# Attention in front of two expert layers: heads taken in pairs and in plain float32

## The chip, the cores and the metric

One core of a Trainium2 chip runs the whole program in one launch. The metric is the device time in microseconds from the first to the last instruction of the program; the kernel before has a median of 1220.96 us over 3 runs (1218.38 to 1221.47).

## The reference

```python
def _attn_ref(q, k, v, n_sink, window):          # q, k, v: 4 x 8 x 768 x 64
    scores = scale * np.matmul(q, k.transpose(0, 1, 3, 2))
    keep = is_sink | in_window                    # keys 0..3, and the 128 keys up to the query
    scores = np.where(keep, scores, -1e9)
    scores = scores - np.max(scores, axis=-1, keepdims=True)
    a = np.exp(scores)
    a = a / (np.sum(a, axis=-1, keepdims=True) + 1e-09)
    return np.matmul(a, v)

x = attn_out.transpose(0, 2, 1, 3).reshape(3072, 512)
x = _moe_ref(x, ...)     # gate, argmax over 8 experts, relu(x @ w1[e]) @ w2[e], times the gate
return _moe2_ref(x, ...) # h = x @ w_in (2048); g = h * clip(h + 3, 0, 6) / 6; g @ w_out
```

All inputs and outputs are float32. There are 32 heads of 768 queries, 64 wide.

## The kernel before, in words

The program has four stages: attention of 32 heads into `x_all`, gating and sorting of the 3072 rows by expert, the expert layer in tiles of 256 rows, and the dense layer in tiles of 512 rows. The change is in the attention alone. Each engine has its own instruction stream, written out by hand, and semaphores tie them.

A head has 6 units, one for each block of 128 queries. A unit needs the keys of its own block, of the block before, and the 4 sink keys, so its scores are 260 columns wide (128 for the first unit). Per unit:

- TensorE `score`: two matmuls in the rounded float32 form (`float32r`). q and k are split in a high and a low part. `q_hl` holds the low part of q on partitions 0 to 63 and the high part on 64 to 127, `k_hi` the high part of k twice, and `k_lo` the low part, so all 128 rows of the array are used for a depth of 64. Lines L1290 and L1291.
- VectorE `mask_min` (L859) adds the mask, scales by -1/8 and takes the row minimum in the same instruction.
- ScalarE `exp` (L660) takes the exponential and the row sum, which costs an instruction more to read the accumulator.
- TensorE `turn`: transposes of the probabilities, one block of 128 keys each (L1305, L1307, L1308). The probabilities of the sinks of four units are packed by ScalarE into 16 columns and transposed once per head (L1302).
- ScalarE `high` (L669) evacuates the transposed block from PSUM as float16, scaled by 2^14; VectorE `low` (L847) evacuates what is left of it. GpSimd can't read PSUM.
- TensorE `values` (L1325): v is split into three bfloat16 parts, and five half-precision matmuls of 64 columns per key block add up in PSUM. The sinks are one plain float32 matmul per head, 16 rows deep and 256 columns wide (L1331).
- VectorE `invert` (L872, L876) and `normalize` (L881) per head: denominators, reciprocals, product into `x_all`.

The splits of q, k and v are done on the way, for the head after or the one after that: VectorE `high_k` (L838), `high_q` (L841) and `first_v` (L868), GpSimd `low_k` (L542), `low_q` (L546), `rest_v` (L553) and `third_v` (L557), ScalarE `second_v` (L674). TensorE starts the first score of a head after `low_k` and `low_q` of it (`kq_low`).

Three score banks and three banks of transposes turn over from unit to unit, the two output banks from head to head. The streams run heads in a loop, two to a turn. SyncE issues the loads of q and k (each head is loaded twice, to both halves of the partitions), of v, of the sink rows (four small transfers a head), and a transfer of 512 KB of zeros a head that clears the rows of `x_sorted` and `y_sorted`. After the last head all engines wait for `normalized`, and SyncE stores x (L453).

GpSimd builds the constants (`ident`, `mask` and others) at the start and counts them in `consts`.

Of the kernel before, what the change touches and what calls it, by code (L numbers as in the profile page):

```python
# [13 lines left out]
P = 128  # L14
# [3 lines left out]
P_SCALE = 2.0 ** 14  # L18


def attention_to_experts_program(nc, qk_t, v, sinks, window, modality, w_gate, bias, w1, w2, w_in, w_out, out):
# [6 lines left out]
    WIDE = P + SINKS + P  # L28
    NB = N // S
# [19 lines left out]
    with ctx:  # L49
# [60 lines left out]
        qk_raw = sf("qk_raw", [P, 2, QK])  # L110
        q_raw, k_raw = qk_raw[:, :, 0:S], qk_raw[:, :, S:QK]
        v_raw = sf("v_raw", [P, 2, BLOCKS, D])
        q_hl = sf("q_hl", [P, 2, S], F32R)
        k_hi = sf("k_hi", [P, 2, KEXT], F32R)
        k_lo = sf("k_lo", [P, 2, KEXT], F32R)
        v1 = sf("v1", [P, 2, BLOCKS, D], BF16)
        v2 = sf("v2", [P, 2, BLOCKS, D], BF16)
        v3 = sf("v3", [P, 2, BLOCKS, D], BF16)
        v_rest = sf("v_rest", [P, BLOCKS, D])
        v_band = sf("v_band", [4 * SINKS, 2, 4, D])  # L120
        s_neg = sf("s_neg", [P, 3, WIDE])
        s_min = sf("s_min", [P, 2, BLOCKS])
        probs = sf("probs", [P, 2, BLOCKS, WIDE])
        p_sum = sf("p_sum", [P, 2, BLOCKS])
        p_rec = sf("p_rec", [P, 2, BLOCKS])
        p_den = sf("p_den", [P, BLOCKS])
        p_sink = sf("p_sink", [P, 2, 16])
        pt_hi = sf("pt_hi", [P, BLOCKS, 2 * P], FP16)
        pt_lo = sf("pt_lo", [P, BLOCKS, 2 * P], FP16)
        sink_t = sf("sink_t", [16, P])  # L130
# [80 lines left out]
        bank = [psum(f"bank{i}", [P, 512]) for i in range(8)]  # L211
        s_bank, pt_bank, o_bank = bank[0:3], bank[3:6], bank[6:8]
        sink_bank = pt_bank[2][0:16, 2 * P:3 * P]


        kq_loaded = [sem("kq_loaded0"), sem("kq_loaded1")]
        v_loaded = [sem("v_loaded0"), sem("v_loaded1")]
        band_loaded = [sem("band_loaded0"), sem("band_loaded1")]
        kq_high = sem("kq_high")
        kq_low = sem("kq_low")  # L220
        v_split = sem("v_split")
        v_first = sem("v_first")
        v_left = sem("v_left")
        v_second = sem("v_second")
        scores = sem("scores")
        unit_open = sem("unit_open")
# [3 lines left out]
        pt_high = sem("pt_high")  # L230
        pt_low = sem("pt_low")
        sink_packed = sem("sink_packed")
        sink_turned = sem("sink_turned")
        sink_copied = sem("sink_copied")
        pv_done = sem("pv_done")
        head_out = sem("head_out")
        den_ready = sem("den_ready")
        rec_ready = sem("rec_ready")
        normalized = sem("normalized")
# [80 lines left out]
        CONSTS = 3  # L320
        W2_BY_DVE = 2
        X_FILLS = (SLOTS + TE) // TE
        assert HEADS - 4 == X_FILLS + ETILES + 1 - N // TE
        FILLS = X_FILLS + ETILES + 1 - N // TE

        def pairs(eng, first, last, body):

            with eng.Fori(first // 2, last // 2) as i:
                body(2 * i, 0, i)
                body(2 * i + 1, 1, i)  # L330


# [29 lines left out]
        def _(sp):  # L362
            def load_kq(n, p, free):
                if free:
                    sp.wait_ge(kq_low, 2 * (n - 1))
                for half in range(2):
                    sp.dma_start(qk_raw[half * D:(half + 1) * D, p, :], qk_t[n, :, :]).then_inc(kq_loaded[p], 16)

            def load_v(n, p, free):
                if free:  # L370
                    sp.wait_ge(v_split, n - 1)
                sp.dma_start(v_raw[:, p], v[n, :, :, :]).then_inc(v_loaded[p], 16)

            def load_band(n, p, free):
                if free:
                    sp.wait_ge(head_out, n - 1)
                for c in range(BLOCKS - 2):
                    sp.dma_start(v_band[SINKS * c:SINKS * (c + 1), p, c, :], v[n, 0:SINKS, 0, :]).then_inc(band_loaded[p], 16)
# [4 lines left out]
            load_kq(0, 0, False)  # L383
            load_kq(1, 1, False)
            load_v(0, 0, False)
            load_v(1, 1, False)
# [9 lines left out]
            def head(n, p, i):  # L396
                load_v(n, p, True)
                load_kq(n + 2, p, True)
                load_band(n, p, True)

            def head_and_x(n, p, i):
                head(n, p, i)
                zero_rows(x_rows, n - 2)

            def head_and_y(n, p, i):
                head(n, p, i)
                zero_rows(y_rows, n - 2 - X_FILLS + N // TE)
# [9 lines left out]
            with sp.If(fits == 1):  # L417
                sp.wait_ge(consts, CONSTS)
                load_band(0, 0, False)
                load_band(1, 1, False)  # L420
                load_kq(2, 0, True)
                load_kq(3, 1, True)
                pairs(sp, 2, 2 + X_FILLS, head_and_x)
                pairs(sp, 2 + X_FILLS, HEADS - 2, head_and_y)
                for n in (HEADS - 2, HEADS - 1):
                    load_v(n, n % 2, True)
                    load_band(n, n % 2, True)
            with sp.If(fits == 0):
                for q in range(2):
                    sp.wait_ge(kq_loaded[q], 32)  # L430
                    sp.wait_ge(v_loaded[q], 16)
                sp.wait_ge(consts, CONSTS)
                for r in range(FILLS):
                    zero_rows(*((x_rows, r) if r < X_FILLS else (y_rows, r - X_FILLS + N // TE)))
                each_head(sp, all_keys_head)
# [60 lines left out]
        def _(pool):  # L496
# [21 lines left out]
            link(nc.gpsimd.memset(v_band[:], 0.0))  # L518
# [19 lines left out]
            link(last)  # L538

            def low_k(n, p):  # L540
                pool.wait_ge(kq_high, 2 * n + 1)
                nc.gpsimd.tensor_tensor(k_lo[:, p], k_raw[:, p], k_hi[:, p], ALU.subtract).then_inc(kq_low, 1)  # L542

            def low_q(n, p):
                pool.wait_ge(kq_high, 2 * n + 2)
                nc.gpsimd.tensor_tensor(q_hl[0:D, p], q_raw[0:D, p], q_hl[0:D, p], ALU.subtract).then_inc(kq_low, 1)  # L546

            def rest_v(n, p, free):

                pool.wait_ge(v_first, n + 1)  # L550
                if free:
                    pool.wait_ge(v_split, n)
                nc.gpsimd.tensor_tensor(v_rest[:], v_raw[:, p], v1[:, p], ALU.subtract).then_inc(v_left, 1)  # L553

            def third_v(n, p):
                pool.wait_ge(v_second, n + 1)
                nc.gpsimd.tensor_tensor(v3[:, p], v_rest[:], v2[:, p], ALU.subtract).then_inc(v_split, 1)  # L557

            def band_attention():
                pool.wait_ge(kq_low, 2)  # L560
                low_k(1, 1)
                low_q(1, 1)

                def head(n, p, i, keys=True):
                    rest_v(n, p, True)
                    low_q(n + 1, 1 - p)
                    third_v(n, p)
                    if keys:
                        low_k(n + 2, p)

                rest_v(0, 0, False)
                third_v(0, 0)
                low_k(2, 0)
                head(1, 1, 0)
                pairs(pool, 2, HEADS - 2, head)
                head(HEADS - 2, 0, HEADS // 2 - 1, False)
                rest_v(HEADS - 1, 1, True)
                third_v(HEADS - 1, 1)
# [9 lines left out]
            with pool.If(fits == 0):  # L588
                for q in range(2):
                    pool.wait_ge(kq_loaded[q], 32)  # L590
                    pool.wait_ge(v_loaded[q], 16)
                pool.wait_ge(kq_high, 4)
                pool.wait_ge(kq_low, 2)
                all_keys()
# [57 lines left out]
        def _(act):  # L652
            def exp(n, p, u, free):
                g = n * BLOCKS + u
                w = P if u == 0 else WIDE
                act.wait_ge(masked, g + 1)
                if free and u == 0:
                    act.wait_ge(turned, (n - 1) * BLOCKS)
                    act.wait_ge(den_ready, n - 1)
                nc.scalar.activation(probs[:, p, u, 0:w], s_neg[:, u % 3, 0:w], ACT.Exp, bias=s_min[:, p, u:u + 1],  # L660
                                     scale=-1.0, accum_out=p_sum[:, p, u:u + 1]).then_inc(exp_done, 1)

            def high(m, u):
                g = m * BLOCKS + u
                w = P if u == 0 else 2 * P
                act.wait_ge(turned, g + 1)
                if not (isinstance(m, int) and m == 0):
                    act.wait_ge(pv_done, g - BLOCKS + 1)
                nc.scalar.activation(pt_hi[:, u, 0:w], pt_bank[u % 3][:, 0:w], ACT.Copy,  # L669
                                     scale=P_SCALE).then_inc(pt_high, 1)  # L670

# [4 lines left out]
            def pack_sinks(m, p, free):  # L676
                act.wait_ge(exp_done, (m + 1) * BLOCKS)
                if free:
                    act.wait_ge(sink_turned, m)
# [912 lines left out]
```

## Time and profile before

| | us |
|---|---|
| median of 3 runs | 1220.96 |
| profiled execution | 1220.35 |
| its span, first to last instruction | 1218.6 |
| attention, last normalization begins | 264.16 |

| stretch, us | TensorE busy | VectorE | ScalarE | GpSimd |
|---|---|---|---|---|
| 27 to 119 | 73.03 | 90.31 | 68.70 | 65.06 |
| 119 to 242 | 97.36 | 120.32 | 90.04 | 85.93 |
| 119.0 to 134.4 (two heads) | 11.98 | 15.15 | 11.43 | 10.88 |

Busy time of an engine in a stretch is the time in which it has an instruction under way. Matmuls overlap each other in the records: each record holds its way through the array too, so the distance between two starts tells the pace and not the length of one.

### The profile page before, as it was taken

The numbers are of one execution on the slowest core, as the hardware profiler recorded it, in microseconds if no ns is written. First come the engines' busy times: TensorE is split into PE (matmuls) and PEld (weight loads), VectorE is DVE, ScalarE is ACT, GpSimd is POOL, SyncE is SP. The second block draws the span as 40 slices with busy tenths as digits, with TensorE's granted clock in tenths as the row PEclk, the third lists the DMA queues.
The fourth block names the chain that finished last, engine by engine and source line by source line (L and its number), as shares of the span: only waits on it lengthen the run. The fifth ranks groups of instructions, "written<-read, shape, count | busy, mean of one in ns | idle before, by whom it ended". The sixth has DMA issues, their size and how long they took to land.

```text
span 1218.6 us, 23043 instructions
## 1 busy us (share of the span) xinstructions
PE 1096.9 (90%) x7298; PEld 930.8 (76%) x7299; DVE 559.2 (46%) x1358; ACT 456.2 (37%) x1170; POOL 277.7 (23%) x243
## 2 busy tenths in 40 slices
PE   4777787786489999999995999999999999999998
PEld 3666676664479989888985788888888888888886
DVE  5999999987612222322243633322322322322222
ACT  3777767773311213311152543222222222222222
POOL 5777767730730001200032322100100100000000
PEclk9999989998689999999998999999999999999999
DMA  6777777733885111421112101200200200000000
GB/s 133 200 197 197 200 200 198 196 118 110 326 344 187 34 65 39 172 69 34 34 34 86 35 1 35 70 1 1 69 1 1 69 0 0 34 0 4 31 1 35
DMA packets 47958, 108.50 MB, mean 89 GB/s; under 512 B 8880, under 2 KB 12976, under 8 KB 47408
## 3 DMA queue, kind: packets, MB, share of 16 engines
q1 hardware_dynamic: 43920, 94.90, 25.5%
q0 software_dynamic: 4000, 13.11, 3.2%
q8 instruction: 22, 0.36, 0.1%
q14 instruction: 16, 0.13, 0.0%
HBM read 67.09 MB, written 40.89 MB: 89 GB/s over the span
## 4 chain that ended last, share of the span: by engine, by line
PE 70%; POOL 11%; issue 9%; DVE 3%; DMA 2%; ACT 2%; SPq 1%; POOLq 1%; DVEq 0%; ACTq 0%
PE bank L1533 20%; PE bank L1519 20%; PE bank L1468 13%; PE bank L1481 12%; POOL q_hl L546 4%; POOL v_rest L553 2%; POOL k_lo L542 2%; POOL v L557 2%; DMA w_raw<-in_w 1%; PE bank L1506 1%; PE bank L1456 1%; PE bank L1420 1%; DVE g_lo L1257 1%; DVE g L1254 1%; ACT relu L807 1%
## 5 line engine op out<-in xcount | busy, mean ns | idle before, releaser
L1254 DVE SCALAR_TENSOR_TENSOR g<-relu,bank 128x512 f32<-128x512 f32 x96 | 66.1, 689 | 285.9 <-ACT relu L807 285.9
L807 ACT ACTIVATE relu<-bank,three 128x512 f32<-128x512 f32 x96 | 66.2, 689 | 293.9 <-PE bank L1519 293.9
L1533 PE MATMUL bank<-w_out_hi,g_hi 128*128 128x512 f32 x384 | 152.7, 398 | 2.9 <-DVE g_lo L1257 2.9
L1519 PE MATMUL bank<-yt_hi,w_in_hi 128*128 128x512 f32 x384 | 149.5, 389 | 1.5 <-DVE yt_lo L1236 1.5
L1533 PE MATMUL bank<-w_out_lo,g_hi 128*128 128x512 f32 x384 | 149.8, 390 | 0.0
L1533 PE MATMUL bank<-w_out_hi,g_lo 128*128 128x512 f32 x384 | 149.6, 390 | 0.0
L1519 PE MATMUL bank<-yt_hi,w_in_lo 128*128 128x512 f32 x384 | 149.5, 389 | 0.0
L1519 PE MATMUL bank<-yt_lo,w_in_hi 128*128 128x512 f32 x384 | 149.4, 389 | 0.0
L1206 DVE SCALAR_TENSOR_TENSOR h_lo<-bank,h_hi 128x256 fp32r<-128x256 f32 x112 | 47.4, 424 | 214.8 <-ACT h_hi L773 214.8
L1468 PE MATMUL bank<-xe_hi,w_hi 128*128 128x256 f32 x448 | 129.0, 288 | 6.2 <-DVE xe_lo L1188 4.2
L1290 PE MATMUL bank<-k_hi,q_hl 128*128 128x260 f32 (+1 forms) x192 | 72.7, 379 | 64.3 <-POOL q_hl L546 42.0
L1468 PE MATMUL bank<-xe_hi,w_lo 128*128 128x256 f32 x448 | 127.9, 285 | 0.0
L1468 PE MATMUL bank<-xe_lo,w_hi 128*128 128x256 f32 x448 | 127.9, 285 | 0.0
L773 ACT ACTIVATE h_hi<-bank 128x256 fp32r<-128x256 f32 x112 | 43.0, 384 | 210.7 <-PE bank L1468 210.7
L660 ACT ACTIVATE probs<-s_neg,s_min 128x260 f32<-128x260 f32 (+1 forms) x192 | 94.3, 491 | 61.8 <-DVE s_min L859 59.7
L1290 PEld LDWEIGHTS bank<-k_hi,q_hl 128*128 128x128 f32 x192 | 38.0, 198 | 81.7 <-issue 45.1
L1468 PEld LDWEIGHTS bank<-xe_hi,w_hi 128*128 128x128 f32 x448 | 86.7, 194 | 15.8 <-issue 12.0
L1257 DVE TENSOR_TENSOR g_lo<-g,g_hi 128x512 fp32r<-128x512 f32 x96 | 66.5, 693 | 66.0 <-ACT g_hi L811 66.0
L615 POOL TENSOR_TENSOR w_lo<-w_raw,w_hi 128x512 fp32r<-128x512 f32 x22 | 28.8, 1323 | 273.5 <-ACT w_hi L753 273.4
L1468 PEld LDWEIGHTS bank<-xe_lo,w_hi 128*128 128x128 f32 x448 | 86.9, 194 | 3.3
L1533 PEld LDWEIGHTS bank<-w_out_hi,g_hi 128*128 128x128 f32 x384 | 72.1, 188 | 21.9 <-DVE g_lo L1257 5.9
L1481 PE MATMUL bank<-w_hi,h_hi 128*128 128x512 f32 x208 | 84.4, 406 | 4.4 <-POOL w_lo L615 3.4
(202 smaller groups left out, 2396.1 us busy)
## 6 DMA issues: line engine op xcount, KB each, us to landing
qk_raw<-in_qk_t SPq DMA_DIRECT2D x64, 389.0 KB, 5.1
w_raw<-in_w SPq DMA_DIRECT2D x24, 512.0 KB, 13.1
x_sorted<-zeros SPq DMA_DIRECT2D x20, 512.0 KB, 3.1
xe<-x_sorted SPq DMA_DIRECT2D x14, 512.0 KB, 4.0
y_sorted<-ye SPq DMA_DIRECT2D x14, 512.0 KB, 3.0
v_raw<-in_v SPq DMA_DIRECT2D x32, 192.0 KB, 2.9
x_plain<-x_all SPq DMA_DIRECT2D x4, 1536.0 KB, 13.0
out_y<-od SPq DMA_DIRECT2D x6, 1024.0 KB, 4.3
```

The costliest lines, as they stand in the source:

```text
L546: nc.gpsimd.tensor_tensor(q_hl[0:D, p], q_raw[0:D, p], q_hl[0:D, p], ALU.subtract).then_inc(kq_low, 1)
L660: nc.scalar.activation(probs[:, p, u, 0:w], s_neg[:, u % 3, 0:w], ACT.Exp, bias=s_min[:, p, u:u + 1], scale=-1.0, accum_out=p_sum[:, p, u: ...
L773: nc.scalar.activation(h_hi[:, j % 2, :], bank[j % 2][:, 0:TE], ACT.Relu).then_inc(h_high, 1)
L807: nc.scalar.activation(relu3[:, j % 2, :], bank[j % 2][:], ACT.Relu, bias=three[:]).then_inc(f_relu, 1)
L1206: nc.vector.scalar_tensor_tensor(h_lo[:, j % 2, :], bank[j % 2][:, 0:TE], 0.0, h_hi[:, j % 2, :], ALU.max, ALU.subtract).then_inc(h_low_re ...
L1254: nc.vector.scalar_tensor_tensor(g6[:, j % 2, :], relu3[:, j % 2, :], 6.0, bank[j % 2][:], ALU.min, ALU.mult).then_inc(g6_ready, 1)
L1257: nc.vector.tensor_tensor(g_lo[:, j % 2, :], g6[:, j % 2, :], g_hi[:, j % 2, :], ALU.subtract).then_inc(g_low_ready, 1)
L1290: nc.tensor.matmul(dst, lhs, k_hi[:, p, lo:lo + w], start=True, stop=False)
L1468: last = nc.tensor.matmul(bank[j % 2][:, 0:TE], w[:, c, j * P:(j + 1) * P], x[:, c, :], start=n == 0, stop=n == 3 * KC - 1)
L1481: last = nc.tensor.matmul(bank[4 + r][:], h[:, j % 2, r * P:(r + 1) * P], w[:, j, :], start=j == 0 and n == 0, stop=j == J1 - 1 and n == 2)
L1519: last = nc.tensor.matmul(bank[j % 2][:], w[:, c, j * P:(j + 1) * P], y[:, p, c, :], start=n == 0, stop=n == 3 * KC - 1)
L1533: last = nc.tensor.matmul(bank[4 + r][:], g[:, j % 2, r * P:(r + 1) * P], w[:, j, :], start=j == 0 and n == 0, stop=j == J2 - 1 and n == 2)
```

## The change

Heads are taken two at a time: head 2i on partitions 0 to 63 and head 2i+1 on 64 to 127, straight from `qk_raw`, with no split of q, k or v. Every score is one plain float32 matmul of 64 rows, every value product one plain float32 matmul of 65 columns against `v_one`, which is v with a column of ones; so the denominators come from TensorE, and the exps no longer take sums. Transposed probabilities of both heads of a unit fill one PSUM bank (4 blocks of 128) and are evacuated once as float32: units 1, 2, 4 and 5 by ScalarE, units 0 and 3 by VectorE. The transposed sinks ride with the evacuation of unit 0 of the next pair. Loops are written out. The sink rows of all heads are loaded once, into `v_band`, over a form that VectorE spreads ahead of its first mask. GpSimd packs the sinks and copies v into `v_one`. A pair is loaded once, by one transfer for q and k and one for v, three deep for q and k.

The core of the diff, shortened:

```diff
-        qk_raw = sf("qk_raw", [P, 2, QK])
+        qk_raw = sf("qk_raw", [P, 3, QK])
+        v_one = sf("v_one", [P, 2, 2, BLOCKS, DV])            # DV = D + 1
+        v_band = sf("v_band", [64, PAIRS, SUNK, DV])          # PAIRS = 16, SUNK = 4
+        p_sink = sf("p_sink", [P, 2, 4, 32])
+        pt = sf("pt", [P, BLOCKS, 4 * P])
+        s_bank, pt_bank, o_bank = bank[0:4], bank[4:6], bank[6:8]
+        BY_DVE = (0, 3)
# SyncE
+            def load_pair(i):
+                if i >= 3:
+                    sp.wait_ge(scores, 2 * BLOCKS * (i - 2))
+                sp.dma_start(qk_raw[:, i % 3, :], qk_t[2 * i:2 * i + 2, :, :].rearrange("n d s -> (n d) s")
+                             ).then_inc(kq_loaded[i % 3], 16)
...
+                for i in range(PAIRS - 2):
+                    for r in range(2 * i, 2 * i + 2):
+                        fill(r)
+                    load_v(i + 2)
+                    if i + 3 < PAIRS:
+                        load_pair(i + 3)
# GpSimd: constants, then
+            nc.gpsimd.memset(v_one[:], 1.0)
+            nc.gpsimd.memset(p_sink[:], 0.0)
+            link(nc.gpsimd.memset(band_form[:], 0.0))
...
+            def with_ones(i):
+                pool.wait_ge(v_loaded[i % 2], 16 * (i // 2 + 1))
+                if i >= 2:
+                    pool.wait_ge(pv_done, (i - 1) * BLOCKS)
+                nc.gpsimd.tensor_copy(v_one[:, i % 2, :, :, 0:D], v_raw[:, i % 2]).then_inc(v_ready, 1)
+            def pack_sinks(i):
+                pool.wait_ge(exp_done, 2 * (i + 1) * BLOCKS)
+                if i >= 2:
+                    pool.wait_ge(turned, (i - 1) * BLOCKS + 1)
+                nc.gpsimd.tensor_copy(p_sink[:, i % 2, 0:2, 0:SROWS].rearrange("p a (u s) -> p a u s", s=SINKS),
+                                      probs[:, :, 2:BLOCKS, P:STEP]).then_inc(sink_packed, 1)
# ScalarE
+            def exp(t):
...
+                for a in range(2):
+                    act.wait_ge(masked, 2 * t + a + 1)
+                    nc.scalar.activation(probs[:, a, u, 0:w], s_neg[:, t % 3, a, 0:w], ACT.Exp,
+                                         bias=s_min[:, i % 2, u, a:a + 1], scale=-1.0).then_inc(exp_done, 1)
+            def copy_turned(t):
...
+                nc.scalar.copy(pt[:, u, :], pt_bank[t % 2][:]).then_inc(copied_act, 1)
+            def band_attention():
+                for t in range(UNITS + 1):
+                    if t < UNITS:
+                        exp(t)
+                    if t > 0 and (t - 1) % BLOCKS in BY_ACT:
+                        copy_turned(t - 1)
# VectorE
+            nc.vector.tensor_copy(v_band[:], band_form[:].unsqueeze(1).broadcast_to([64, PAIRS, SUNK, DV])
+                                  ).then_inc(band_blank, 1)
+                for t in range(UNITS + 5):
+                    if t < UNITS:
+                        mask_min(t)                  # both heads of the unit
+                    i, u = t // BLOCKS, t % BLOCKS
+                    if u == 2:
+                        copy_first(i)                # pt[:, 0], with the sinks of pair i - 1
+                    elif u == 4 and i >= 1:
+                        normalize(i - 1)             # both heads, 768 columns
+                    elif u == 5 and t < UNITS:
+                        copy_third(i)
# TensorE
+            def score(t):
...
+                if t >= 2:
+                    pe.wait_ge(masked, 2 * (t - 1))
+                for a in range(2):
+                    rows = slice(a * D, (a + 1) * D)
+                    nc.tensor.matmul(s_bank[2 * (t % 2) + a][:, 0:w], qk_raw[rows, i % 3, u * P:(u + 1) * P],
+                                     qk_raw[rows, i % 3, S + lo:S + lo + w], start=True, stop=True).then_inc(scores, 1)
+            def values(t):
...
+                for a in range(2):
+                    dst = o_bank[a][:, u * DV:(u + 1) * DV]
+                    for kb in ((0,) if u == 0 else (u - 1, u)):
+                        last = nc.tensor.matmul(dst, pt[:, u, n * P:(n + 1) * P], v_one[:, i % 2, a, kb, :],
+                                                start=u == 0, stop=False, skip_group_check=True)
+                        n += 1
+            def band_attention():
+                for t in range(-2, UNITS + 3):
+                    i, u = t // BLOCKS, t % BLOCKS
+                    if t + 2 < UNITS:
+                        score(t + 2)
+                    if 0 <= t <= UNITS:
+                        turn(t)                      # waits for the copy of unit t - 2 and both exps of t
+                    if u == 2 and i >= 1:
+                        sink_values(i - 1)           # 2 calls, 16 rows deep, 260 columns
+                    elif u >= 4 and 0 <= t < UNITS:
+                        values(t + u - 8)
+                        values(t + u - 7)
+                    elif u == 0 and i >= 1:
+                        values(t - 2)
+                        values(t - 1)
```

## Rows read from the trace of the kernel before

**Rows 1.** The page's busy time, share and instructions by engine.
```profile
PE 1096.9 (90%) x7298; PEld 930.8 (76%) x7299; DVE 559.2 (46%) x1358; ACT 456.2 (37%) x1170; POOL 277.7 (23%) x243
```
**Rows 2.** Stretches: us, busy per engine (count), granted clock, DMA share, GB/s.
```profile
119.00:134.40 15.40, 11.98 (x164) 10.42 (x162) 15.15 (x48) 11.43 (x43) 10.88 (x9) 1.00 0.71 197
```
**Rows 3.** Waits of 119 to 134.4 us: in total, times, longest.
```profile
PE bank L1290 <- POOL q_hl L546: 3.0, 2, 1.5
```
**Rows 4.** Groups of 119 to 134.4 us: busy, mean ns, idle before.
```profile
L841 DVE CAST q_hl<-qk_raw 128x768 fp32r<-128x768 f32 x2 | 2.7, 1346 | 0.0
L881 DVE TENSOR_TENSOR x_all<-bank,p_rec 128x384 f32 x2 | 1.1, 546 | 0.0
```
**Rows 5.** Timeline of the start: start us, us, engine, line.
```profile
0.87 0.96 POOL L506 MEMSET zeros<- 128x1024 f32 x1
6.37 0.13 POOL L537 MEMSET mask<- 128x4 f32 x2
8.49 0.55 DVE L841 CAST q_hl<-qk_raw 128x768 fp32r<-128x768 f32 x1
...
14.47 0.28 DVE L859 CUSTOM_DVE_ANT_0 s_neg<-bank,mask 128x128 f32<-128x128 f32 x1
14.68 0.42 DVE L859 CUSTOM_DVE_ANT_0 s_neg<-bank,mask 128x260 f32<-128x260 f32 x1
15.03 0.42 DVE L859 CUSTOM_DVE_ANT_0 s_neg<-bank,mask 128x260 f32<-128x260 f32 x1
...
25.18 0.32 PEld L1290 LDWEIGHTS bank<-k_hi,q_hl 128*128 128x128 f32 x1
```
**Rows 6.** Timeline of the end of the attention.
```profile
264.16 0.56 DVE L881 TENSOR_TENSOR x_all<-bank,p_rec 128x384 f32<-128x384 f32 x1 [1.25 <-PE bank L1331]
264.75 0.39 SPq L453 DMA_DIRECT2D x_plain<-x_all  x1
```
**Rows 7.** Groups by shape, 0 to 400 us.
```profile
L660 ACT ACTIVATE probs<-s_neg,s_min 128x260 f32<-128x260 f32 x160 | 81.8, 511 | 54.7 <-DVE s_min L859 52.6
L660 ACT ACTIVATE probs<-s_neg,s_min 128x128 f32<-128x128 f32 x32 | 12.5, 390 | 7.1 <-DVE s_min L859 7.1
L1216 DVE COPY ye<-bank 128x512 f32<-128x512 f32 x2 | 1.4, 691 | 2.8 <-PE bank L1481 2.8
L787 ACT COPY ye<-bank 128x512 f32<-128x512 f32 x2 | 1.2, 587 | 4.4 <-PE bank L1481 4.4
```
**Rows 8.** TensorE: timeline at 60 and 286 us, line L1331 (min/median/max), chain.
```profile
60.43 0.13 PEld L1325 LDWEIGHTS bank<-v,pt_lo 128*128 128x128 f16 x2
60.60 0.29 PEld L1331 LDWEIGHTS bank<-v_band,sink_t 16*128 16x128 f32 x2
61.23 0.19 PEld L1290 LDWEIGHTS bank<-k_hi,q_hl 128*128 128x128 f32 x1 [0.33 <-DVE s_min L859]
...
61.58 0.14 PEld L1308 LDWEIGHTS bank<-ident,probs 128*128 128x128 f32 x1
61.69 0.24 PEld L1325 LDWEIGHTS bank<-v,pt_hi 128*128 128x128 f16 x3
...
61.91 0.19 PEld L1290 LDWEIGHTS bank<-k_hi,q_hl 128*128 128x128 f32 x1
...
60.61 0.69 PE L1331 MATMUL bank<-v_band,sink_t 16*128 16x256 f32 x2
...
L1331 PEld LDWEIGHTS bank<-v_band,sink_t x64: 181/184/328, 29.8 to 263.5; 16*128 16x128 f32 x64
L1331 PE MATMUL bank<-v_band,sink_t x64: 373/478/792, 29.8 to 263.7; 16*128 16x256 f32 x64
...
286.12 0.32 PEld L1409 LDWEIGHTS bank<-ident,logits_t 16*128 16x128 f32 x4 [0.46 <-ACT logits_t L732]
...
346.55 1.43 PE bank L1468 x12
347.98 1.39 PE bank L1481 x6
```

More of the change, by code:

```diff
@@ L318, in attention_to_experts_program @@
         o_stored = sem("o_stored")
-        CONSTS = 3
+        CONSTS = 5
+        BY_DVE = (0, 3)
+        BY_ACT = tuple(u for u in range(BLOCKS) if u not in BY_DVE)
         W2_BY_DVE = 2
         X_FILLS = (SLOTS + TE) // TE
-        assert HEADS - 4 == X_FILLS + ETILES + 1 - N // TE
         FILLS = X_FILLS + ETILES + 1 - N // TE
[L326 to L330, printed above, removed]
         def plan_at(eng, row, k, lo, hi):
@@ L433, in _ @@
                 for r in range(FILLS):
[L434 removed]
+                    fill(r)
                 each_head(sp, all_keys_head)
@@ L555, in third_v @@
-            def third_v(n, p):
-                pool.wait_ge(v_second, n + 1)
-                nc.gpsimd.tensor_tensor(v3[:, p], v_rest[:], v2[:, p], ALU.subtract).then_inc(v_split, 1)
-            def band_attention():
[L560 to L578, printed above, removed]
+            halves = [band_form[32 * a:32 * a + 32, :, D] for a in range(2)]
@@ L663, in high @@
[L663 to L670, printed above, removed]
-            def second_v(n, p):
-                act.wait_ge(v_left, n + 1)
-                nc.scalar.copy(v2[:, p], v_rest[:]).then_inc(v_second, 1)
@@ L689, in head @@
-            def head(n, p, i, free=True):
-                for u in range(BLOCKS):
-                    exp(n, p, u, free)
-                    if u == 0:
-                        pack_sinks(n - 1, 1 - p, not (isinstance(n, int) and n < 3))
-                    if u == 2:
-                        sink(n - 1, not (isinstance(n, int) and n == 1))
-                    if u < 3:
-                        high(n - 1, u + 3)
-                    else:
-                        high(n, u - 3)
-                    if u == 3:
-                        second_v(n, p)
@@ new lines, in sink_values @@
+            def sink_values(i):
+                pe.wait_ge(copied_dve, len(BY_DVE) * (i + 1) + 1)
+                if i == 0:
+                    pe.wait_ge(band_loaded, 16 * 2 * SUNK)
+                for a in range(2):
+                    rows = slice(32 * a, 32 * a + SROWS)
+                    last = nc.tensor.matmul(o_bank[a][:, 2 * DV:BLOCKS * DV], pt[rows, 0, 2 * P:3 * P],
+                                            v_band[rows, i].rearrange("p u d -> p (u d)"),
+                                            start=False, stop=True, skip_group_check=True)
+                last.then_inc(pair_summed, 1)
```

424 lines of the change are left out of this document (136 added, 288 removed).

## The prediction

> **What bounds the kernel now.** I read the page's busy shares and its slices first, to see in which part the change lies: TensorE is busy 90% of the span [rows 1], but the lines changed all belong to the attention, which fills only the first 265 of 1218.6 us. There the second view, the stretches, says something else [rows 2]: between 119.0 and 134.4 us, two heads long, VectorE is busy 15.15 of 15.40 us, TensorE 11.98, ScalarE 11.43, GpSimd 10.88. A head takes 7.7 us, and VectorE has no air in it. The waits of the same stretch name its partner: TensorE's first score of a head waits 1.5 us for `q_hl` L546 on GpSimd, and that is the only long wait it has [rows 3]. The groups of the stretch say where the time goes [rows 4]: the rounded copy of q takes VectorE 1.35 us, though the first of the program, made while GpSimd is idle, takes 0.55 us [rows 5]. So what bounds a head is the ring of splits between VectorE and GpSimd, with TensorE close behind: it would need only some 12 us for two heads.
>
> The end of the stage is the normalization at 264.16 us, and the first store of x leaves at 264.75 [rows 6]. All behind it is unchanged and starts from there, so a microsecond saved before is a microsecond of the whole.
>
> **What the change takes away.** All splits of q, k and v, on three engines; the second half of each evacuation; the accumulator reads of the exps. VectorE keeps, for a pair of heads: 12 mask-and-min, of which in sequence one of 260 columns takes about 0.35 us (10) and one of 128 about 0.21 (2), 3.9 us; the copies of 384 and 512 columns from PSUM, by the rows of 0.55 and 0.69 us at those sizes, 1.25; the normalization, 768 columns in one, estimated at 0.95 from 0.55 for 384, with two small ones ahead of it that I put at 0.2 each, 1.35. Together 6.5 us [rows 4, 5, 7]. ScalarE: 10 exps of 260 at 0.51, two of 128 at 0.39, four copies of 512 at 0.59: 8.2 us at the most [rows 7]. GpSimd has two copies. The two engines that set the pace with 15.4 us are down to about half of that, in an order with two to three units between producer and consumer. What is late next is TensorE.
>
> **What TensorE then costs.** Its rows [rows 8]:
> - A plain float32 matmul goes as two passes, each with its own weight load: L1331 shows 64 records for 32 calls. Its two loads begin 0.107 us apart (0.29 less one of 0.184), its matmuls 0.32 apart (0.69 less the last, 0.373); 0.32 less the first load leaves 0.213 us a pass of 256 columns, 0.83 ns a column. So 260 columns cost 0.216 a pass, 128 cost 0.107, 65 cost 0.054.
> - Entering and leaving a matmul of few rows costs more: the last half-precision load starts at about 60.46 and the next thing could follow at 60.50, but L1331's load starts at 60.60; L1331 ends its passes at 60.60 + 0.107 + 0.427 = 61.13 and the next load starts at 61.23. That is 0.10 on either side, and a load of 0.107 with nothing to hide it.
> - Where the row count stays, loads are hidden: in the expert stage 12 matmuls of 256 columns take 1.43 us and 6 of 512 take 1.39, each with a load of its own: 0.119 and 0.232. 256 more columns are worth 0.113, so the matmul of 256 fills its 0.119 alone, with the load of the next beside it.
> - Transposes follow each other at 0.11 (61.58, 61.69); I take 0.107, 128 columns at the rate above. The half-precision values that end at 61.91 go five in 0.22 us.
>
> For a pair, now: transposes 23 x 0.107 = 2.46. Values: 22 calls of 65 columns, 44 passes; streaming (0.054) is less than a load (0.107), so the load sets the pitch, between 0.107 and 0.119, I take 0.112: 4.93. Switching from 128 rows to 64 and back in each of 6 steps: 6 x (0.10 + 0.107 + 0.10 + 0.03 for the first transposed load) = 2.0. Scores: five steps of two heads, 260 columns, and one of 128. Sinks: two calls of 16 rows and 260 columns with their own entry.
>
> The scores are where the sum is open. The two heads lie on rows 0 to 63 and 64 to 127 and write different banks; nothing in the trace shows two matmuls on different rows. Either they run one behind the other, four passes, 0.864 a step, as the two passes of L1331 do on the same rows, or the first pass of the second head runs beside the second pass of the first, three passes, 0.648. Two passes (0.432) would need the matmuls out of order. I take three: what keeps L1331's passes apart is that both need the same rows, and here only neighbours in the queue share them. Scores: 5 x 0.648 + 3 x 0.107 = 3.56; sinks likewise 0.10 + 0.107 + 3 x 0.216 = 0.85. With 0.2 for waits handed over late: 2.46 + 4.93 + 2.0 + 3.56 + 0.85 + 0.2 = 14.0 us a pair, against 15.4. With four passes each the scores are 4.75, sinks 1.07: 15.4 us.
>
> The Trainium skill (TensorE: Matmul & The Clock Gate, Part 3, "The mechanism") says that matmuls on different row groups start some 4 ns apart and run together, while matmuls stay in program order; no run so far shows it here. By that the step is the three passes.
>
> **Beginning and end.** GpSimd must fill `v_one` (1560 columns, 1.4 us by 0.96 for 1024) [rows 5], `p_sink` and `band_form`, with four selects and two hand-overs more, about 2.4 us together; the constants were ready near 6.5 us, now near 8.9. VectorE then copies 4160 columns into `v_band` ahead of its first mask: 3.0 us at the rate of the early cast (0.55 for 768), 2.2 to 4.4 as bounds. First mask at 11.9 instead of 14.47 [rows 5]. A pair's q and k are as many bytes as one head's two loads were before, and come 16 times instead of 32, so they are not late. From the first mask: one unit's latency (about 1.5), TensorE slow at first as before, where a load of L1290 still takes 0.32 us at 25 us, not 0.19 (1.5), 16 pairs, and after the last sink one normalization (1.4) and some slack (0.5). End = 11.9 + 4.9 + 16 x 14.0 = 240.8 instead of 264.7: 24 us less. The stall-free cover of VectorE and ScalarE: the shortest steps are of 1.4 us on TensorE, and there ScalarE needs 1.0 + 0.6; it catches up in the three steps with values (3.2 us each).
>
> Against the profiled execution's 1220.35 us that gives 1196.5, and 1197 against the median of 1220.96 (0.6 higher). A difference under 0.3%, 3.7 us, can't be told from none.
>
> **Rivals.**
> 1. The two heads' scores run one after the other: 15.4 a pair, end at 11.9 + 4.9 + 246 = 263, 1219 us, no change to be measured. For it: the one float32 matmul in the trace shows its passes in sequence. Against: same rows there. Small terms decide within it: 0.2 us a pair more or less is 3 us.
> 2. Full overlap, two passes: 5 x 0.216 + 0.107 + 0.216 = 1.4 less, 12.6 a pair, 22 us further: 1175. Against it: nothing in the trace shows matmuls of one engine overtaking.
> 3. The other side: a weight load is not hidden under the matmul before it when the matmul is this short. Then a pass of values costs 0.107 + 0.054 = 0.161, 44 of them 7.1 instead of 4.9, 16.2 a pair, end at 276, 1232 us; with rival 1 on top, 1254. It decides from 1.5 us a pair, 0.034 a pass. For it: four L1409 with 16 columns have their loads 0.06 apart (0.32 less one of 0.14, in three), which both readings allow. Against: the expert rows hide a load of this very size, and the half-precision values with loads and matmuls alike short go at 0.044.
>  The Trainium skill (same page, Part 3, "What overlaps and what doesn't") says that loads overlap matmuls in flight only where the row group differs. By it this rival would be the forecast; the trace disagrees, since 0.119 a matmul of 256 columns on all 128 rows has no room for a load [rows 8].
> 4. It doesn't do what it says: an evacuation or the chain score, mask, exp, turn becomes the bound, or the unrolled code is fetched late. ScalarE's 8.2 us leaves 5.8 free, so a loss beyond a microsecond a pair (1213 us) is unlikely.
>
> **Chances.** Forecast 0.56 (1188 to 1208), rival 1 0.22 (1213 to 1226), rival 2 0.07, rival 3 0.09, rival 4 0.06. Faster by over 0.3% (below 1217.3): forecast, rival 2, 0.35 of rival 1, most of 4: 0.75. Same: half of rival 1 and a little of 4: 0.13. Slower: 0.12. The range for 8 in 10 reaches from between the forecast and rival 2 to the end of rival 1: 1183 to 1226.
>
> **What would show it.** Between two pairs' first transposes the profile should show 14.0 us; TensorE's waits near zero in the middle of the stage, VectorE busy under 60%. Score matmuls of the second head starting about 0.22 after those of the first (0.43: rival 1). Loads of values 0.11 apart (0.16: rival 3). First mask near 12 us; x stored near 241. It is wrong if TensorE waits in each step for ScalarE's copies or exps, or if the stage's end doesn't carry through to the whole.

## The result: 1169.14 us, and where the 51 us went

The changed kernel takes 1169.14 us (median of 4 runs, 1167.79 to 1170.21) beside 1220.06 (median of 4) for the kernel before: a ratio of 0.9583, interval 0.9565 to 0.9600. The way was right, the size was not: 51 us were gained where 24 had been forecast, and the range went down to 1183 only.

The page of the kernel after: busy times, granted clock by slices, and the chain that ended last.

```profile
PE 1099.3 (94%) x6226; PEld 912.5 (78%) x6227; DVE 426.1 (36%) x1054; ACT 386.0 (33%) x754; POOL 127.2 (11%) x155
PEclk9999999966999999999998999999999999999999
PE 89%; DVE 3%; DMA 2%; ACT 2%; POOL 1%; issue 1%; POOLq 0%; SPq 0%; DVEq 0%; ACTq 0%
```

Against [rows 1] TensorE's busy time over the whole program is the same within 3 us, while VectorE lost 133 us, ScalarE 70 and GpSimd 150. The counterpart of [rows 2] is this stretch of the attention after (us, busy of TensorE, its loads, VectorE, ScalarE, GpSimd, granted clock, DMA share, GB/s):

```profile
40.00:200.00 160.00, 160.00 (x1227) 123.06 (x1224) 86.21 (x375) 89.72 (x207) 13.26 (x26) 1.00 0.50 155
```

TensorE has no gap in 160 us, and VectorE is busy 54% where it was 98%. The wait of [rows 3] has no successor in the middle of the stage. What is left of waits from 40 to 180 us is mostly the other engines waiting for TensorE; the third row, TensorE's own loads, is 0.3 us once a pair and lies beside matmuls that are still running (in total, times, longest):

```profile
DVE s_neg L771 <- PE banks L1167: 60.6, 46, 2.2
ACT pt L639 <- PE banks L1186: 32.2, 23, 1.9
PEld banks L1167 <- DVE s_min L771: 4.1, 12, 0.3
```

The timeline of the start and the end of the stage, for [rows 5, 6]:

```profile
9.02 2.32 DVE L824 COPY v_band<-band_form 64x4160 f32<-64x4160 f32 x1 [2.53 <-POOL band_form L524]
...
11.27 0.28 DVE L771 CUSTOM_DVE_ANT_0 s_neg<-banks,mask 128x128 f32<-128x128 f32 x1
...
212.53 0.96 DVE L800 TENSOR_TENSOR x_all<-banks,p_rec 128x768 f32<-128x768 f32 x1
213.58 6.34 SPq L430 DMA_DIRECT2D x_plain<-x_all  x4
```

The store of x leaves at 213.58 us in place of 264.75 [rows 6]: 51.2 us, which is the whole gain within 0.3 us.

The pace, from TensorE's timeline, and line L1167 in two slices of 0.1 us, at the beginning and in the middle of the batch that starts at 104.77:

```profile
104.77 0.71 PE L1167 MATMUL banks<-qk_raw 64*128 64x260 f32 x4
105.41 0.66 PE L1186 MATMUL banks<-ident,probs 128*128 128x128 f32 x4
...
109.42 1.90 PE L1205 MATMUL banks<-v_one,pt 128*128 128x65 f32 x16
111.25 0.71 PE L1167 MATMUL banks<-qk_raw 64*128 64x260 f32 x4
...
116.55 0.71 PE L1216 MATMUL banks<-v_band,pt 16*128 16x260 f32 x4
117.19 0.71 PE L1167 MATMUL banks<-qk_raw 64*128 64x260 f32 x4
...
L1167 PE MATMUL banks<-qk_raw x2: 483/483/483, 104.8 to 104.8; 64*128 64x260 f32 x2
...
L1167 PE MATMUL banks<-qk_raw x2: 379/379/379, 105.1 to 105.1; 64*128 64x260 f32 x2
```

104.77 and 117.19 are the same place in two pairs: 12.42 us a pair, where 14.0 were predicted and 15.4 stood before. A batch is the two scores of a unit, one of each head; it takes 0.64 us to the first transpose. Two passes start together and two more start together 0.32 later: both heads run both of their passes side by side. The prediction's sign for its own case was a second head that starts 0.22 us behind the first; in the trace's records the two are less than 0.01 us apart. The sinks do the same, 0.64 from 116.55 to 117.19, about as much as one sink matmul took alone in [rows 8].

### The profile page after: what moved, and what is told of

It is laid out like the page before. It is cut to its first block, busy times and chain, and to the rows that moved or that the text cites. A ratio compares the mean times of both kernels' runs of the same rounds, so it can differ in the third digit from the quotient of the medians.

```text
span 1167.6 us, 17935 instructions
## 1 busy us (share of the span) xinstructions
PE 1099.3 (94%) x6226; PEld 912.5 (78%) x6227; DVE 426.1 (36%) x1054; ACT 386.0 (33%) x754; POOL 127.2 (11%) x155
## 4 chain that ended last, share of the span: by engine, by line
PE 89%; DVE 3%; DMA 2%; ACT 2%; POOL 1%; issue 1%; POOLq 0%; SPq 0%; DVEq 0%; ACTq 0%
PE banks L1405 21%; PE banks L1391 21%; PE banks L1340 13%; PE banks L1353 12%; PE banks L1205 7%; PE banks L1167 5%; PE banks L1186 5%; DMA w_raw<-in_w 2%; PE banks L1292 1%; PE banks L1328 1%; PE banks L1378 1%; PE banks L1216 1%; DVE g_lo L1134 1%; DVE g L1131 1%; ACT relu L737 1%
## 5 line engine op out<-in xcount | busy, mean ns | idle before, releaser
L1405 PE MATMUL banks<-w_out_hi,g_hi 128*128 128x512 f32 x384 | 152.7, 398 | 2.9 <-DVE g_lo L1134 2.9
L1391 PE MATMUL banks<-yt_hi,w_in_hi 128*128 128x512 f32 x384 | 149.5, 389 | 1.5 <-DVE yt_lo L1113 1.5
L1405 PE MATMUL banks<-w_out_lo,g_hi 128*128 128x512 f32 x384 | 149.8, 390 | 0.0
L1405 PE MATMUL banks<-w_out_hi,g_lo 128*128 128x512 f32 x384 | 149.7, 390 | 0.0
L1391 PE MATMUL banks<-yt_hi,w_in_lo 128*128 128x512 f32 x384 | 149.5, 389 | 0.0
L1391 PE MATMUL banks<-yt_lo,w_in_hi 128*128 128x512 f32 x384 | 149.4, 389 | 0.0
L1340 PE MATMUL banks<-xe_hi,w_hi 128*128 128x256 f32 x448 | 128.8, 287 | 6.2 <-DVE xe_lo L1065 4.3
L1340 PE MATMUL banks<-xe_lo,w_hi 128*128 128x256 f32 x448 | 127.7, 285 | 0.0
L1340 PE MATMUL banks<-xe_hi,w_lo 128*128 128x256 f32 x448 | 127.6, 285 | 0.0
L1340 PEld LDWEIGHTS banks<-xe_lo,w_hi 128*128 128x128 f32 x448 | 86.6, 193 | 3.4
```

Source lines behind the costliest of these rows:

```text
L1340: last = nc.tensor.matmul(bank[j % 2][:, 0:TE], w[:, c, j * P:(j + 1) * P], x[:, c, :], start=n == 0, stop=n == 3 * KC - 1)
L1391: last = nc.tensor.matmul(bank[j % 2][:], w[:, c, j * P:(j + 1) * P], y[:, p, c, :], start=n == 0, stop=n == 3 * KC - 1)
L1405: last = nc.tensor.matmul(bank[4 + r][:], g[:, j % 2, r * P:(r + 1) * P], w[:, j, :], start=j == 0 and n == 0, stop=j == J2 - 1 and n == 2)
```

## The experiments

**What the overlap of the heads is worth.** Both heads' scores on the same rows:

```diff
-                    rows = slice(a * D, (a + 1) * D)
+                    rows = slice(0, D)
```

> The changed kernel with both score matmuls of a unit on rows 0 to 63, so that the scores of the second head are taken from the first head's q and k; everything else as it was. Theory A, the two heads run beside each other because their rows differ: on the same rows the four passes follow each other, a batch of two scores (load of the first to load of the next transpose) goes from 0.64 to 1.07 us, 5 x 0.432 + 0.213 = 2.4 us a pair, 16 pairs 38 us: 1207 us. Theory B, a float32 matmul of 64 rows is simply faster than its two passes (both passes at once in the idle half of the array): nothing changes, 1169 us.

Measured: 1409.56 us (1408.42 to 1409.72). Neither theory: 240 us more, not 38. The stretch and the loads of one batch in that kernel:

```profile
40.00:200.00 160.00, 160.00 (x552) 121.66 (x552) 43.46 (x169) 43.41 (x94) 6.25 (x12) 1.00 0.27 85
...
104.16 1.36 PEld L1167 LDWEIGHTS banks<-qk_raw 64*128 64x128 f32 x4 [0.66 <-issue]
106.19 0.72 PEld L1186 LDWEIGHTS banks<-ident,probs 128*128 128x128 f32 x4 [0.66 <-issue]
```

TensorE is busy all the time and does half as much: four transposes' loads take 0.72 us where they take 0.42 at full pace. It is the lower of the two levels of its clock, 1.2 GHz, though the clock column says 1.00. The column is made from records of the clock's changes, and the first such record of this run lies at 458.9 us, a rise to full speed; ahead of the first record the column reads 1.00 whatever the clock is. The kernel after has its first record, also a rise, at 17.6 us, the kernel before at 27.8, and there too the pace is low until then (a batch of 1.17 us at 15.81, a load of 0.32 us at 25.18 [rows 5]). The matmuls around 458.9 us bear the reading out, four transposes of the stage behind the attention in each row:

```profile
456.89 1.05 PE L1292 MATMUL banks<-ident,x_all 128*128 128x128 f32 x4
459.63 0.60 PE L1292 MATMUL banks<-ident,x_all 128*128 128x128 f32 x4
```

So the clock never rose in the whole attention, and rose 5 us into the stage behind it. The batch itself (2.03 us at this level) can be set against the changed kernel's own slow start, where it was 1.17: 0.86 more, two passes of 0.43. So the passes do queue on the same rows, but the price at full pace was still missing. The same edit in one unit of six gives it:

```diff
+                    rows = slice(0, D) if u == 1 else slice(a * D, (a + 1) * D)
```

> The changed kernel with both score matmuls on rows 0 to 63 in one of the six units only (that unit's second head is scored from the first head's q and k). With same rows in all units TensorE stayed at half pace through the whole attention, so that run could not give the price of the overlap at full pace. Theory A, matmuls on the same rows queue: that unit's batch goes from 0.64 to 1.07 us, 16 x 0.43 = 7 us more than the changed kernel: 1176 us, at full pace. Theory B, no overlap of rows is at work: 1169.

Measured: 1176.26 us (1176.02 to 1178.95), 6.8 above the 1169.47 of the changed kernel on the same chip. Theory A. Its loads at that unit:

```profile
111.52 0.73 PEld L1167 LDWEIGHTS banks<-qk_raw 64*128 64x128 f32 x4
112.59 0.42 PEld L1186 LDWEIGHTS banks<-ident,probs 128*128 128x128 f32 x4 [0.34 <-issue]
```

The first transpose comes 1.07 us behind the first load in place of 0.64. The same in three units of six (`u in (1, 2, 3)`), to see whether the pace breaks:

> The changed kernel with both score matmuls on rows 0 to 63 in units 1, 2 and 3 of six (their second head is scored from the first head's q and k). With one unit so, TensorE kept its full pace and lost 7 us; with all six it stayed at half pace through the attention and lost 240 us. Theory A, the queue on the same rows is all that is paid here and the pace holds: 3 x 16 x 0.43 = 21 us more than the changed kernel, 1190 us. Theory B, the pace falls in part of the attention, where the transposes then lie 0.21 us apart in place of 0.11: well over 1200 us.

Measured: 1190.69 us (1190.18 to 1192.43), ratio 0.9751. Theory A: 21 us more, full pace. The stretch:

```profile
40.00:200.00 160.00, 160.00 (x1110) 124.24 (x1108) 77.82 (x335) 81.35 (x187) 12.23 (x23) 1.00 0.53 165
```

By these two runs, all scores at that price and at full pace would cost 38 us, and the sinks queued as well another 7: an estimate of 1214 us for this kernel with the heads one behind the other, where the prediction's first rival had 1219.

The changed kernel once more, as the measure for these:

> The changed kernel itself, to be compared on one chip with the next: 1169 us; its ratio to the kernel before 0.958.

Measured: 1169.47 us (1168.54 to 1170.47), ratio 0.9573.

**Whether the load sets the pace of the values.** The second key block of a product with 33 of its 65 columns:

```diff
+                        lo = D // 2 if kb == u and u > 0 else 0
-                        last = nc.tensor.matmul(dst, pt[:, u, n * P:(n + 1) * P], v_one[:, i % 2, a, kb, :],
+                        last = nc.tensor.matmul(dst[:, lo:], pt[:, u, n * P:(n + 1) * P], v_one[:, i % 2, a, kb, lo:],
```

> The changed kernel with the second key block of each value product multiplied with 33 of its 65 columns (the other 32 columns of that block are left out). Theory A, the weight load sets the pace of the values (0.114 us a pass with 65 columns, 0.054 of which is streaming): no difference, 1169 within 2 us, the passes stay 0.11 apart. Theory B, load and streaming follow each other: 20 of 44 passes a pair lose 32 columns at 0.83 ns, 0.53 us a pair, 8.5 us: 1160.5 us.

Measured: 1169.92 us (1167.49 to 1171.23), ratio 0.9569 (0.9556 to 0.9582). Theory A. TensorE's timeline:

```profile
107.83 1.87 PE L1206 MATMUL banks<-v_one,pt 128*128 128x65 f32 x16
109.63 0.71 PE L1167 MATMUL banks<-qk_raw 64*128 64x260 f32 x4
```

16 passes take 1.80 us, 1.83 in the changed kernel: nearly half of them streaming half as long saves next to nothing. The streaming lies under the loads.

**Whether the split of the evacuation matters.** All but unit 0 by ScalarE:

```diff
-        BY_DVE = (0, 3)
+        BY_DVE = (0,)
```

(and VectorE's `copy_third` left out)

> The changed kernel with the evacuation of unit 3 moved from VectorE to ScalarE: five to one in place of four to two. Theory A, TensorE alone bounds the pair of 12.4 us and ScalarE (8.2 us of work a pair, 8.8 then) has a step or more of slack everywhere: within 2 us of 1169. Theory B, the split is what keeps TensorE from waiting (the transposes of unit 5 need the copy of unit 3): TensorE waits some 0.3 to 0.6 us a pair, 1174 to 1179 us.

Measured: 1169.72 us (1166.96 to 1170.08), ratio 0.9558 (0.9545 to 0.9572). Theory A. From 40 to 180 us:

```profile
40.00:180.00 140.00, 140.00 (x1068) 107.26 (x1069) 68.67 (x317) 85.17 (x192) 12.29 (x23) 1.00 0.57 178
```

TensorE has no gap with five to one either, so the choice of four to two bought no time: which engine evacuates unit 3 is off the path.

**What held the kernel before.** GpSimd's subtractions for q and k on 8 columns from the third head on:

```diff
-                nc.gpsimd.tensor_tensor(k_lo[:, p], k_raw[:, p], k_hi[:, p], ALU.subtract).then_inc(kq_low, 1)
+                w = KEXT if isinstance(n, int) and n < 2 else 8
+                nc.gpsimd.tensor_tensor(k_lo[:, p, 0:w], k_raw[:, p, 0:w], k_hi[:, p, 0:w], ALU.subtract).then_inc(kq_low, 1)
```

(and `low_q` likewise)

> The kernel before with GpSimd's two subtractions for q and k done on 8 columns only from the third head on (the rest of the low parts is left out). It weighs the first step of the prediction. Theory A, VectorE and GpSimd hold each other up and set the pace of a head: the casts L841 and L838 fall from 1.35 and 1.23 to 0.55 and 0.57 us, VectorE's 15.15 us for two heads become 12.2, TensorE's own work is about 12, so 12.3 us for two heads in place of 15.4, 50 us less: 1171 us. Theory B, something else sets it (the transfers at 196 GB/s, or the order of the waits): under 10 us less.

Measured: 1196.06 us (1195.26 to 1196.47), 27 us less than the kernel before on the same chip (1222.80): the way of theory A, half its size. The stretch, the two casts (groups of 40 to 180 us), and what GpSimd does beside the slow one:

```profile
119.00:133.00 14.00, 12.77 (x172) 10.74 (x168) 13.74 (x49) 10.97 (x43) 4.57 (x9) 1.00 0.84 225
...
L840 DVE CAST k_hi<-qk_raw 128x788 fp32r<-128x788 f32 x20 | 24.6, 1228 | 0.0
L843 DVE CAST q_hl<-qk_raw 128x768 fp32r<-128x768 f32 x20 | 10.9, 544 | 0.0
...
125.16 0.92 POOL L559 TENSOR_TENSOR v<-v_rest,v 128x384 bf16<-128x384 f32 x1 [1.90 <-ACT v L676]
...
125.27 1.23 DVE L840 CAST k_hi<-qk_raw 128x788 fp32r<-128x788 f32 x1
```

The cast of q is fast again; the cast of k is issued 0.11 us behind another GpSimd operation, the one for v, and ends 0.42 after it. The trace of the kernel before has both: from 40 to 240 us each cast of q meets the subtraction for k (L542) and ends 0.42 us after it, and all casts of k but one meet L557 and end 0.43 after it. GpSimd's operations are no longer for it: L557, beside the cast, takes 0.92 us, as L553 does, also 384 columns and without one of these casts. So the next kernel cuts the two operations for v to one block of six as well:

```diff
+                w = BLOCKS if isinstance(n, int) and n < 2 else 1
+                nc.gpsimd.tensor_tensor(v3[:, p, 0:w], v_rest[:, 0:w], v2[:, p, 0:w], ALU.subtract).then_inc(v_split, 1)
```

(and `rest_v` likewise)

> As before_light_pool, and GpSimd's two subtractions for v as well on one block of six only (the rest is left out). In that run the cast of q fell to 0.54 us, the cast of k stayed at 1.23 beside GpSimd's L557 for v, and the kernel lost 27 us in place of 50. Theory A, a VectorE cast is slow when it meets a GpSimd operation: the cast of k falls too, to 0.57 to 0.8 us, VectorE's 13.8 us for two heads become 12.5 to 13.0, 13 to 20 us less than 1196: 1176 to 1183 us. Theory B, the cast of k is slow by itself there: 1196 us.

Measured: 1170.17 us (1169.84 to 1170.54), beside 1221.29 for the kernel before on that chip, and 6 us better than theory A allowed. Its stretch and its casts:

```profile
119.00:200.00 81.00, 80.35 (x1083) 70.47 (x1083) 79.34 (x324) 73.47 (x281) 13.22 (x54) 1.00 0.89 250
...
L842 DVE CAST k_hi<-qk_raw 128x788 fp32r<-128x788 f32 x23 | 14.2, 617 | 0.0
L845 DVE CAST q_hl<-qk_raw 128x768 fp32r<-128x768 f32 x23 | 12.5, 545 | 0.0
```

Both casts are fast, and TensorE and VectorE are both full. The old plan, once GpSimd is out of VectorE's way, takes as long as the changed kernel; the change gets there without leaving work out. The casts alone are worth 0.80 and 0.61 us a head by these rows, an estimate of 42 us over the 30 heads that were lightened. The lighter kernels also shorten what TensorE waited for in [rows 3], and the runs don't part the two.

**Fewer changes between 64 and 128 rows.** TensorE takes two units at a time (the other streams are moved by one unit to fit):

```diff
-                for t in range(-2, UNITS + 3):
+                for t in range(-2, UNITS + 3, 2):
                     i, u = t // BLOCKS, t % BLOCKS
-                    if t + 2 < UNITS:
-                        score(t + 2)
-                    if 0 <= t <= UNITS:
-                        turn(t)
+                    for s in (t + 2, t + 3):
+                        if s < UNITS:
+                            score(s)
+                    for s in (t, t + 1):
+                        if 0 <= s <= UNITS:
+                            turn(s)
                     if u == 2 and i >= 1:
                         sink_values(i - 1)
-                    elif u >= 4 and 0 <= t < UNITS:
-                        values(t + u - 8)
-                        values(t + u - 7)
+                    elif u == 4 and 0 <= t < UNITS:
+                        for s in range(t - 4, t):
+                            values(s)
...
```

> The changed kernel with TensorE taking two units at a time: scores of t+2 and t+3, then transposes of t and t+1, then sinks or values; the other engines' orders moved to fit (ScalarE copies a unit one exp later, VectorE's copies and the normalization come one unit later). Same work. Theory A, each change between scores on 64 rows and work on 128 costs 0.3 us (0.10 + 0.107 + 0.10) and TensorE alone bounds the pair: three changes fewer a pair, 0.9 us of 12.4, 14.5 us in all: 1154.5 us. Theory B, with two units at once TensorE waits for the exps and copies in the steps without values, which gives the gain back: 1165 to 1175 us.

Measured: 1154.66 us (1153.63 to 1155.62), ratio 0.9453 (0.9441 to 0.9466). Theory A to the microsecond. Its loads, with the same place in two pairs as the first row and the last:

```profile
101.81 0.74 PEld L1168 LDWEIGHTS banks<-qk_raw 64*128 64x128 f32 x8
...
107.64 0.30 PEld L1217 LDWEIGHTS banks<-v_band,pt 16*128 16x128 f32 x4 [0.17 <-issue]
108.27 0.52 PEld L1168 LDWEIGHTS banks<-qk_raw 64*128 64x128 f32 x8 [0.34 <-issue]
109.14 0.85 PEld L1187 LDWEIGHTS banks<-ident,probs 128*128 128x128 f32 x8 [0.34 <-issue]
...
113.23 0.74 PEld L1168 LDWEIGHTS banks<-qk_raw 64*128 64x128 f32 x8
```

It takes 11.42 us a pair, 1.0 less than 12.42, for three round trips between 64 and 128 rows fewer. On top of it the sinks on 64 rows, so that they and the scores behind them divide the rows in the same way:

```diff
-                    rows = slice(32 * a, 32 * a + SROWS)
+                    rows = slice(64 * a, 64 * a + 64)
```

(and the sinks' tiles and loads moved to fit)

> two_units with the two sink matmuls on 64 rows each (0 to 63 and 64 to 127, zeros behind the 16 rows that count) in place of 16 rows at 0 and 32, so that they and the scores behind them divide the rows in the same way. Theory A, it is the change of the division that costs 0.10 us and leaves the next load uncovered: scores follow the sinks with nothing between, 0.2 us a pair, 3 us less than two_units: 1151.5 us. Theory B, the 0.2 us belong to each group of matmuls whatever its rows, or the deeper sinks cost more: as two_units, 1154.5.

Measured: 1152.38 us (1151.5 to 1154.04), ratio 0.9435 (0.9422 to 0.9448); the interval meets that of two_units, so the times alone don't part them. The loads do:

```profile
108.19 0.30 PEld L1217 LDWEIGHTS banks<-v_band,pt 64*128 64x128 f32 x4 [0.17 <-issue]
108.52 0.64 PEld L1168 LDWEIGHTS banks<-qk_raw 64*128 64x128 f32 x8
109.49 0.86 PEld L1187 LDWEIGHTS banks<-ident,probs 128*128 128x128 f32 x8 [0.34 <-issue]
```

From the sinks' load to the transposes' 1.30 us in place of 1.50, and the scores' loads are fetched while the sinks still run. Theory A: it is the change of the division that costs. Its median is the lowest of the versions run.

**How the matmuls overtake.** Two kernels on the base of two_units in which VectorE waits for all four scores of a batch, so that their order is free. First the heads in turn (first head of t, second of t, first of t+1, second of t+1):

> As two_units, but VectorE waits for all four scores of a batch, so that their order can be changed; order first head, second head, first head, second head. Theory A and B alike: four matmuls of 260 columns on two halves of the rows need 0.107 + 2 x 0.432 + 0.10 = 1.07 us from load to load, and VectorE starts 0.43 us later: as two_units, or up to 5 us more if VectorE's later start reaches TensorE.

Measured: 1162.43 us (1162.08 to 1163.15), 7.8 more than two_units where 5 at most were expected: the later start of VectorE reaches TensorE in every pair. The stretch and the places:

```profile
40.00:180.00 140.00, 138.19 (x1127) 114.88 (x1126) 75.44 (x340) 81.06 (x190) 12.45 (x24) 1.00 0.57 177
...
102.03 0.30 PEld L1219 LDWEIGHTS banks<-v_band,pt 16*128 16x128 f32 x4 [0.17 <-issue]
102.86 0.55 PEld L1170 LDWEIGHTS banks<-qk_raw 64*128 64x128 f32 x8 [0.53 <-issue]
103.76 0.85 PEld L1189 LDWEIGHTS banks<-ident,probs 128*128 128x128 f32 x8 [0.34 <-issue]
104.75 3.20 PEld L1208 LDWEIGHTS banks<-v_one,pt 128*128 128x128 f32 x28
```

The scores' load comes 0.83 us after the sinks' where two_units needs 0.63, in the step without values. The loads of the values come 0.99 us after the next transposes' where it was 0.82. Together that is 0.37 of the 0.39 us that a pair takes longer; what delays the second is not shown. Then the same with the order first head of t, first head of t+1, second of t, second of t+1:

```diff
-score_two(t + 2, ((0, 0), (0, 1), (1, 0), (1, 1)))
+score_two(t + 2, ((0, 0), (1, 0), (0, 1), (1, 1)))
```

> As alternate, but in the order first head of unit t, first head of t+1, second head of t, second head of t+1. Theory A, each half of the rows has its own line and TensorE lets a matmul of the other half overtake: 1.07 us a batch as in alternate, same time. Theory B, matmuls start in order, and one whose rows are taken holds up all behind it: the second and third start together at 0.43, the fourth at 0.86, 1.50 us a batch, 3 x 0.43 = 1.3 us a pair, 20 us more than alternate.

Measured: 1163.35 us (1162.85 to 1163.55), 0.9 more than alternate, and nothing like 20. The loads around one batch, and line L1170 in the 0.1 us at its start:

```profile
100.32 0.75 PEld L1170 LDWEIGHTS banks<-qk_raw 64*128 64x128 f32 x8
101.41 0.85 PEld L1189 LDWEIGHTS banks<-ident,probs 128*128 128x128 f32 x8 [0.34 <-issue]
...
L1170 PE MATMUL banks<-qk_raw x2: 483/483/483, 100.3 to 100.3; 64*128 64x260 f32 x2
```

The batch takes 1.09 us (1.08 in alternate) where strict order would make it 1.50, and two matmuls start at once though the first two in the program want the same rows. Since matmuls on the same rows queue (same_rows_unit1), one of the two is the third of the program: it has overtaken the second. Theory A. The order meant here is that of the calls in the kernel; the trace doesn't name the rows or the call of a record, so the overtaking rests on this argument and on the 0.41 us of a batch.

## Why the prediction was wrong, step by step

- **What bounds the kernel before**: right. VectorE's casts are held up by GpSimd's operations; with GpSimd lightened the old kernel falls to 1170. That TensorE stood close behind at some 12 us for two heads is borne out too: it is full at that time. Which operation meets which cast had not been read: the cast of q is held by the subtraction for k, the cast of k by the one for v.
- **What is late next**: right. TensorE, without a gap, and ScalarE and VectorE wait for it.
- **A pass of the values, 0.112 us**: right, 0.114 a pass when the 1.83 us of sixteen are shared out, their entry included. The entry and exit of 0.10 and the uncovered load of 0.107 are right too: a batch of scores is 0.107 + 0.432 + 0.10 = 0.64, to the hundredth.
- **The scores**: the step that failed. The sum took three passes for a batch of two heads (0.648 us); it is two (0.432). The reason given was that two passes would need matmuls out of order. They do come out of order where their rows differ, as the two experiments on order show. That is 1.4 us a pair with the sinks. The error was to let the two passes of one head hold back the other head's first pass, whose rows were free. The two-pass case was the second rival, with 12.6 us a pair and 1175 us, and was given 7 chances in 100.
- **The allowance of 0.2 us a pair for waits**: not needed; with two passes and without it the prediction's own sum is the measured 12.4. Both together are 16 x 1.58 = 25.3 us of the 27 that were missed.
- **Start and end**: 14.8 us outside the 16 pairs (213.5 less 198.7) in place of 16.8. The copy into `v_band` took 2.32 us, near the lower bound of 2.2 and not 3.0, and the slow start of TensorE was over at 17.6 us.
- **Rivals**: heads one behind the other (1219), loads not hidden (1232) and an engine other than TensorE (1213) are out. By same_rows_unit1 and same_rows_units123 the first would have cost some 38 us for the scores alone; narrow_values shows the loads to hide the streaming of the values; in five_to_one more work on ScalarE cost nothing.

The Trainium skill (TensorE: Matmul & The Clock Gate, Part 3, "The mechanism") had the side-by-side start of matmuls on different row groups, and the trace agrees: two start within the same 0.1 us slice. It also holds matmuls to program order; one_after_other goes against that for these float32 matmuls, 1.09 us a batch and not 1.50, and the measurement decides. The sentence of the same Part ("What overlaps and what doesn't") that loads overlap matmuls in flight only where the row group differs is not borne out: 16 passes on all 128 rows go at 0.114 us, less than a load of 0.107 and 65 columns of 0.054 behind each other.

## What to carry to other kernels

Count TensorE by its passes and by the rows they take: work for disjoint halves of the rows cost as much as one half's, in both orders that were run, so a contraction of 64 is worth pairing even at plain float32. Going from 128 rows to 64 and back costs 0.3 us here, one change between two divisions 0.20 (sinks_64), and grouping the calls of one division gave back 15 us. A granted clock of 1.00 at the beginning of a trace says nothing before the first change of the clock: set the distance of two transposes beside it. Where a VectorE copy within SBUF takes twice its length, look for the GpSimd operation that runs beside it, in the timeline, before counting either engine as full.

## What the runs showed of the hardware that was not expected

- A float32 matmul's two passes on one half of the rows and those on the other half behave as independent lines: a later matmul overtakes an earlier one whose rows are taken (1.08 and 1.09 us a batch in the two orders, where strict order would make it 1.50).
- A TensorE with no gap from 12 to 450 us stayed at its lower level: with all scores on rows 0 to 63 its clock first rose at 458.9 us (loads of four transposes 0.72 us in place of 0.42), in the changed kernel at 17.6. With half of the units so, it rose at 22.2 us and stayed up through the attention. The runs don't show why, nor where between the two it turns; this stays open.
- A VectorE cast issued 0.11 us behind a GpSimd operation of 0.92 us took 1.23 us in place of 0.62, and the GpSimd operation kept its length. In the kernel before, the cast of q, issued 0.93 us behind one of 1.86 us, took 1.35 in place of 0.54. Both end 0.42 us after the GpSimd operation.
